# Routing and expert loads of a mixture-of-experts stage: experts taken last to first, weights loaded later, the choice of experts computed in the stage before

## The chip, the cores and the metric

The kernel runs on one core of a Trainium2 chip. The metric is the device time of one execution in microseconds (us), lower is better. TensorE (PE) multiplies matrices, VectorE (DVE), ScalarE (ACT) and GpSimd (POOL) do elementwise work, and SyncE (SP) issues DMA transfers. SP and ACT each feed a hardware DMA queue of their own, GpSimd a software one; all three share 16 DMA engines.

## What is computed

Three stages run one after another. The first is a delta-rule attention over 4 batches, 8 heads, 768 steps and head size 48, whose output is 3072 rows of 384. The second is a dense layer, `relu(x @ w_in)**2 @ w_out`, of inner width 2048. The third is the one that the change touches:

```
def _moe2_ref(x, w_skip, w_gate, w1, w2):
    do_compute = x @ w_skip > 0
    out = x.copy()
    xc = x[do_compute]
    logits = xc @ w_gate                      # 8 experts
    e_idx = np.argmax(logits, axis=1)
    probs = softmax(logits)                   # gate_w: that of e_idx
    for e in range(8):
        mask = e_idx == e
        h = np.maximum(xc[mask] @ w1[e], 0.0) # 384 -> 1024
        y[mask] = gate_w[mask, None] * (h @ w2[e])
    out[do_compute] = xc + y
```

Counted from the reference's inputs, 2169 of the 3072 rows are computed, and the experts 0 to 7 get 68, 31, 460, 265, 870, 127, 217 and 131 of them. In tiles of 128 rows that is 1, 1, 4, 3, 7, 1, 2 and 2 tiles, 21 in all.

## The kernel before

All products are made in a split form: each float32 operand is held as a high and a low part, and three matmuls give one product. The dense stage (`dense`) walks over 6 blocks of 512 tokens. In its idle slots it also splits the weights of the 8 experts and stores the parts in HBM. After the last block comes a tail: PE transposes the last four tiles of 128 rows and computes their 9 scores, ACT copies each tile to `row` (L919), DVE writes the scores to `row` and `logits` (L979, L980), and SP stores each tile twice, to `x2_rows` (input of the experts' gathers) and to `rows_out` (the kernel's output, which the experts overwrite in part), both at L845. SP then waits until these stores have landed (L877), and all engines meet at the end of the block (L761).

The expert stage (`experts`) begins with SP issuing `route_rows` (a table of constants, L1171) and then, at L1175, the four weight parts (w1h, w1l, w2h, w2l, 1.5 MB each, 6 MB an expert) of experts 0 and 1, in one of 3 buffers each. Expert 2 is issued once the first gather has landed. Expert e from 3 on is issued when the expert three before it has finished all its tiles. After each expert's issue SP waits for its transfers and then counts `w_ready` up (L1190). All this stands in one loop over the experts in SP's own order, so nothing overtakes a wait.

Meanwhile DVE works out the routing, a chain in which every instruction waits for the one before: the best expert of each row and `chosen` (L1238 to L1248), then two small PE products for the ranks (L1425, L1426), then ranks, first places, the columns and lanes of a table (L1253 to L1302) that PE sums up (L1431), and the sizes that every engine reads into registers. GpSimd then gathers the rows of a tile (slot) by indirect DMA (L1397), and scatters the results (L1406). The loop over slots on PE is `hT(i), up(i+1), xT(i+2), down(i)`: `xT` (L1448) transposes the gathered rows, `up` is the product with w1, `hT` (L1469) transposes the hidden rows, `down` is the product with w2. `up` waits for `w_ready` of its expert. Slots go by expert, 0 to 7, so that they are slot 0; slot 1; slots 2 to 5; 6 to 8; 9 to 15; 16; 17 and 18; 19 and 20.

Of the kernel before, what the change touches and what calls it, by code (L numbers as in the profile page):

```python
# [11 lines left out]
DM = H * D  # L12
KD = DM // 128
NTOK = B * S
NTILE = NTOK // 128
# [729 lines left out]
BT = 4  # L745
NBLK = NTILE // BT
# [5 lines left out]
def dense(nc, w1, w2, parts1, parts2, cf, x2, out, logits, s_const, early):  # L752
# [8 lines left out]
    with ExitStack() as ctx:  # L761
# [14 lines left out]
        row = sb("row", [128, BT, XW])  # L776
# [7 lines left out]
        rows_out = [[sem(f"{n}_rows{j}") for j in range(BT)] for n in ("x2", "out")]  # L784
# [27 lines left out]
        def _(sp):  # L812
# [20 lines left out]
            def store(tb, before, now):  # L833

                if before is not None:
                    for j in range(BT):
                        pass_e(tb - 1, NE // 2 + j, *before, before if j < 2 else now)
                for j in range(BT):
                    if now is not None:
                        pass_e(tb, j, *now, now)  # L840
                    sp.wait_ge(lg_done, tb * BT - BT + j + 2)
                    at = (tb * BT - BT + j) * 128
                    for n, (dst, w) in enumerate(((x2, XW), (out, DM))):
                        rows = dst[at:at + 128, 0:w] if isinstance(tb, int) else dst[bass.ds(at, 128), 0:w]
                        sp.dma_start(rows, row[:, j, 0:w]).then_inc(rows_out[n][j], 16)  # L845
# [8 lines left out]
            for f in range(RW, NF1):  # L854
                if f == RW:
                    load_e(0, 0, 0)
                    load_e(1, 0, 0)
                sp.wait_ge(wl_done, 2 * (f - RW) + 2)
                early.load_w(sp, f)
                if f >= NE and f % 2 == 0:  # L860
                    pass_e(0, f // 2 - NE // 2, 0, 0, (0, 0))
            sp.wait_ge(early.xT_stored, 16 * 2 * G * NS)
# [12 lines left out]
            for n in range(2):  # L875
                for j in range(BT):
                    sp.wait_ge(rows_out[n][j], 16 * NBLK + 16)  # L877

        @block.scalar
        def _(act):  # L880
# [63 lines left out]
            loop(act, body, lambda tb: [out_T(tb)] + [rows(tb, j) for j in range(BT)])  # L944

        @block.vector
        def _(dve):
# [56 lines left out]

            dve.sem_inc(lg_done, 1)
            dve.wait_ge(s_const, 32)
            nc.vector.tensor_copy(sg[:, :, 0:C], ident.unsqueeze(1).broadcast_to([128, KD, C])).then_inc(eye_done, 1)
            loop(dve, body, lambda tb: [out_T(tb)] + [scores(tb, j) for j in range(BT)])
# [60 lines left out]
F2 = 1024  # L1069
NF2 = F2 // 128  # L1070
BUFS = 3
SLOTS = NTILE + NE
COLS = SLOTS + 3
EMPTY = 4096.0


def route_constants():

    e, n = np.arange(NE), np.arange(NTILE)
    parts = dict(  # L1080
        part=np.zeros(1), order=NE - e, fresh=(np.tile(n, (NE, 1)) > 0).reshape(-1) * 1.0, full=np.where(n > 0, 128.0 * n, -1.0),
        tile32=n - 32.0, lane=np.arange(128), column=np.arange(COLS))
    row = np.concatenate([v.astype(np.float32) for v in parts.values()])
    c = np.tile(row, (128, 1)).astype(np.float32)
    c[:, 0] = np.arange(128)
    at, where = 0, {}
    for k, v in parts.items():
        where[k] = slice(at, at + len(v))
        at += len(v)
    return c, where  # L1090


def experts(nc, x2, parts1, parts2, cf, cr_d, logits, out, s_const):
# [3 lines left out]
    _, where = route_constants()  # L1097
    width = max(s.stop for s in where.values())
    with ExitStack() as ctx:
# [10 lines left out]
        cr = sb("route_rows", [128, width])  # L1110
        cr16 = sb("route_rows16", [128, width], bf16)
        ones = sb("ones", [128, 128])
        top = sb("top", [128, NTILE])
        shifted, expd = sb("shifted", [128, NE]), sb("expd", [128, NE])
        best, gate = sb("best", [128, 1]), sb("gate", [128, 1])
        go = sb("go", [128, NTILE])
        chosen = sb("chosen", [128, NE, NTILE])
# [3 lines left out]
        nt, tend = sb("nt", [128, NE]), sb("tend", [128, NE])  # L1121
        pos, posi = sb("pos", [128, NTILE]), sb("posi", [128, NTILE], i32)
# [20 lines left out]
        cr_loaded = sem("cr_loaded")  # L1143
# [4 lines left out]
        chosen_done, lane_done = sem("chosen_done"), sem("lane_done")  # L1148
# [20 lines left out]
        @block.sync  # L1169
        def _(sp):  # L1170
            sp.dma_start(cr[:], cr_d).then_inc(cr_loaded, 16)  # L1171

            def load(e):
                for dst, src in ((w1h, parts1[0]), (w1l, parts1[1]), (w2h, parts2[0]), (w2l, parts2[1])):
                    sp.dma_start(dst[:, e % BUFS].bitcast(f32), src[e].rearrange("(k p) f -> p k f", p=128)).then_inc(w_loaded[e % BUFS], 16)  # L1175
# [48 lines left out]
        def _(dve):  # L1224
# [8 lines left out]
            def over_e(t):  # L1233
                return t.unsqueeze(2).broadcast_to([128, NTILE, NE])

            lg = logits[:, :, 1:1 + NE]

            link(nc.vector.reduce_max(top[:], lg, axis=AX.X))  # L1238
            link(nc.vector.memset(ones[:], 1.0))
            link(nc.vector.tensor_scalar(go[:], logits[:, :, 0], 0.0, None, ALU.is_gt))  # L1240

            by_tile = chosen[:].rearrange("p e t -> p t e")
            link(nc.vector.tensor_tensor(by_tile, lg, over_e(top[:]), ALU.is_equal))
            dve.wait_ge(cr_loaded, 16)
            link(nc.vector.tensor_tensor(tmp[:], chosen[:], c("order").unsqueeze(2).broadcast_to([128, NE, NTILE]), ALU.mult))
            link(nc.vector.reduce_max(pos[:], tmp[:].rearrange("p e t -> p t e"), axis=AX.X))
            link(nc.vector.tensor_tensor(chosen[:], tmp[:], pos[:].unsqueeze(1).broadcast_to([128, NE, NTILE]), ALU.is_equal))
            nc.vector.tensor_tensor(chosen[:], chosen[:], go[:].unsqueeze(1).broadcast_to([128, NE, NTILE]), ALU.mult).then_inc(chosen_done, 1)  # L1248
            dve.wait_ge(chosen_done, 1)
# [14 lines left out]
            link(nc.vector.tensor_tensor(nt[:], tend[:], nt[:], ALU.subtract))  # L1264
            link(nc.vector.tensor_scalar(nt[:], nt[:], 128.0, None, ALU.mult))
            link(nc.vector.tensor_tensor(rank[:], rank[:], nt[:].unsqueeze(2).broadcast_to([128, NE, NTILE]), ALU.add))
# [3 lines left out]
            link(nc.vector.tensor_scalar(top[:], go[:], -128.0 * 64, 128.0 * 64, ALU.mult, ALU.add))  # L1270
            link(nc.vector.tensor_tensor(posi[:], pos[:], top[:], ALU.add))
# [10 lines left out]
            for half in range(2):  # L1282
# [3 lines left out]

            link(nc.vector.tensor_tensor(owner8[:], c("column").unsqueeze(2).broadcast_to([128, COLS, NE]),
                                         tend[:].unsqueeze(1).broadcast_to([128, COLS, NE]), ALU.is_ge))
# [8 lines left out]
            link(nc.vector.tensor_copy(sizes[:, 1:1 + NE], tend[:]))  # L1297
# [72 lines left out]
        def _(pool):  # L1370
# [6 lines left out]
            pool.sem_inc(row_done, 1)  # L1377
            nc.gpsimd.indirect_dma_start(out[:, :], bass.IndirectOffsetOnAxis(ap=sidx[:, 0:1], axis=0), row[:], None,
# [29 lines left out]

            gather(0)
# [101 lines left out]
def program(nc, kh, vh, qt, bt, w_in, w_out, w_sg, w1, w2, c32, c16, cr, out):  # L1511

    f32, f16 = mybir.dt.float32, mybir.dt.float16
    xT = nc.dram_tensor("x_tiles", (NTILE, DM, 128), f32, kind="Internal").ap()
    x2 = nc.dram_tensor("x2_rows", (NTOK, XW), f32, kind="Internal").ap()
    parts1 = [nc.dram_tensor(f"w1_{n}", (NE, DM, F2), f32, kind="Internal").ap() for n in ("high", "low")]
    parts2 = [nc.dram_tensor(f"w2_{n}", (NE, F2, DM), f32, kind="Internal").ap() for n in ("high", "low")]
    with ExitStack() as ctx:
        cf = ctx.enter_context(nc.sbuf_tensor("cf", [128, 512], f32))
        ch = ctx.enter_context(nc.sbuf_tensor("ch", [128, LEVELS + 2, 128], f16))  # L1520
        logits = ctx.enter_context(nc.sbuf_tensor("logits", [128, NTILE, 1 + NE], f32))
        s_const = ctx.enter_context(nc.semaphore("s_const"))
        with ExitStack() as both:
            early = Handover(nc, both, w_in, w_out, w_sg, xT)
            attention(nc, kh, vh, qt, bt, c32, c16, cf, ch, xT, s_const, early)
            dense(nc, w1, w2, parts1, parts2, cf, x2, out, logits, s_const, early)
        experts(nc, x2, parts1, parts2, cf, cr, logits, out, s_const)
# [21 lines left out]
```

## Time and profile before

| | |
|---|---|
| median of 3 runs | 1017.03 us (1016.94 to 1018.07) |
| profiled execution | 1022.3 us, its span 1020.5 us |
| PE busy | 928.2 us (91%) |
| DVE, ACT, POOL busy | 593.9, 477.6, 259.6 us |
| mean granted TensorE clock | 0.96 |
| DMA | 178.77 MB, mean 175 GB/s |

The profile is of one execution. Its second part cuts the span into 40 slices of 25.5 us with one digit each, the busy share in tenths:

```profile
PE   5799999999998899999999999999941799999996
DVE  6688887888873766445445454454445344544543
DMA  5223333324214796664665755747559896771350
GB/s 149 48 62 92 87 80 68 92 82 95 50 35 126 228 318 223 218 239 173 242 237 199 245 203 205 243 168 246 203 202 386 291 324 226 279 279 37 100 212 13
```

PE is near full everywhere but in slices 29 to 31, from about 740 to 815 us, where the dense stage ends and the expert stage begins. Busy shares are averages; the chain of work that ended last tells what that stretch waits for.

### The profile page before, as it was taken

How to read it: one execution, taken by the hardware profiler on the slowest of the kernel's cores; microseconds unless marked ns; L12 is line 12 of the kernel's file. 1: busy time of each engine (PE TensorE's matmuls, PEld its weight loads, DVE VectorE, ACT ScalarE, POOL GpSimd, SP SyncE). 2: the span in 40 equal slices, each digit the busy share in tenths (PEclk: the TensorE clock that was granted, in tenths of full speed). 3: DMA queues.
4: the chain of work that ended last, by engine and by line, in shares of the span. 5: the costliest groups of instructions: out<-in, count | busy, mean ns of one | idle time of the engine just before them, and what ended most of it. 6: DMA issues, size and time to landing. Idle time of an engine off the chain costs nothing. (4 is left out here: it accounts for less than half of the span.)

```text
span 1020.5 us, 25500 instructions
## 1 busy us (share of the span) xinstructions
PE 928.2 (91%) x9651; PEld 783.7 (77%) x9652; DVE 593.9 (58%) x1205; ACT 477.6 (47%) x850; POOL 259.6 (25%) x250
## 2 busy tenths in 40 slices
PE   5799999999998899999999999999941799999996
PEld 3688877888877688888888888888831688889886
DVE  6688887888873766445445454454445344544543
ACT  3577676677764655434434444344320233333331
POOL 4666665666650000000000000000001123233232
PEclk9899999999998899999999999999975999999998
DMA  5223333324214796664665755747559896771350
GB/s 149 48 62 92 87 80 68 92 82 95 50 35 126 228 318 223 218 239 173 242 237 199 245 203 205 243 168 246 203 202 386 291 324 226 279 279 37 100 212 13
DMA packets 97280, 178.77 MB, mean 175 GB/s; under 512 B 7867, under 2 KB 66547, under 8 KB 97201
## 3 DMA queue, kind: packets, MB, share of 16 engines
q1 hardware_dynamic: 93968, 170.33, 50.2%
q0 software_dynamic: 2944, 6.75, 2.0%
q8 instruction: 59, 0.97, 0.4%
q10 hardware_dynamic: 288, 0.56, 0.2%
q14 instruction: 21, 0.16, 0.1%
HBM read 111.09 MB, written 68.92 MB: 176 GB/s over the span
## 5 line engine op out<-in xcount | busy, mean ns | idle before, releaser
L968 DVE TENSOR_TENSOR g<-r 128x512 f32<-128x512 f32 x96 | 66.4, 692 | 178.1 <-ACT r L906 177.8
L906 ACT ACTIVATE r<-bank_d 128x512 f32<-128x512 f32 x96 | 57.4, 598 | 212.1 <-PE bank_d L1017 212.1
L1015 PE MATMUL bank_d<-xh,wi_l 128*128 128x512 f32 x288 | 115.2, 400 | 4.1 <-DVE wi_l L950 4.1
L1371 POOL MEMSET xg<- 128x393 f32 x1 | 0.4, 427 | 453.0 <-POOLq L761 453.0
L1016 PE MATMUL bank_d<-xl,wi_h 128*128 128x512 f32 x288 | 113.1, 393 | 0.0
L1017 PE MATMUL bank_d<-xh,wi_h 128*128 128x512 f32 x288 | 113.1, 393 | 0.0
L1015 PE MATMUL bank_d<-gh,wo_l 128*128 128x512 f32 x288 | 113.0, 392 | 0.0
L460 DVE TENSOR_TENSOR yh<-bank_a,ch 128x512 f16<-128x512 f32 x144 | 92.5, 684 | 33.8 <-PE bank_a L583 33.7
L1016 PE MATMUL bank_d<-gl,wo_h 128*128 128x512 f32 x288 | 112.2, 390 | 0.0
L1017 PE MATMUL bank_d<-gh,wo_h 128*128 128x512 f32 x288 | 112.2, 389 | 0.0
L331 ACT ACTIVATE P<-bank_a 128x512 f16<-128x512 f32 x120 | 65.4, 596 | 78.4 <-PE bank_a L601 78.1
L440 DVE SCALAR_TENSOR_TENSOR aq<-bank_a,beta,cf 128x256 f32<-128x256 f32 x192 | 79.3, 478 | 21.9 <-PE bank_a L554 21.9
L263 POOL TENSOR_TENSOR ah<-aq,cf 128x1024 f16<-128x1024 f32 x24 | 61.1, 2547 | 87.7 <-DVE aq L440 87.7
L338 ACT ACTIVATE PT<-bank_a 128x512 f16<-128x512 f32 x144 | 79.0, 614 | 0.0
L1015 PEld LDWEIGHTS bank_d<-xh,wi_l 128*128 128x128 f32 x288 | 54.7, 190 | 15.1 <-issue 4.3
L972 DVE TENSOR_TENSOR gl<-g,gh 128x512 fp32r<-128x512 f32 x96 | 65.8, 685 | 0.0
L1015 PEld LDWEIGHTS bank_d<-gh,wo_l 128*128 128x128 f32 x288 | 54.0, 188 | 14.1 <-DVE gl L972 2.8
L962 DVE TENSOR_TENSOR el<-er,eh 128x1024 fp32r<-128x1024 f32 x48 | 58.8, 1225 | 8.3 <-ACT eh L900 8.3
L1017 PEld LDWEIGHTS bank_d<-xh,wi_h 128*128 128x128 f32 x288 | 54.6, 190 | 11.6
L1016 PEld LDWEIGHTS bank_d<-xl,wi_h 128*128 128x128 f32 x288 | 54.8, 190 | 10.8
L1017 PEld LDWEIGHTS bank_d<-gh,wo_h 128*128 128x128 f32 x288 | 54.1, 188 | 11.4
L1016 PEld LDWEIGHTS bank_d<-gl,wo_h 128*128 128x128 f32 x288 | 54.1, 188 | 11.0
(179 smaller groups left out, 2013.7 us busy)
## 6 DMA issues: line engine op xcount, KB each, us to landing
er<-w SPq DMA_DIRECT2D x48, 512.0 KB, 5.1
w_high<-eh SPq DMA_DIRECT2D x48, 512.0 KB, 2.6
w_low<-el SPq DMA_DIRECT2D x48, 512.0 KB, 3.8
w1h<-w_high SPq DMA_DIRECT2D x8, 1536.0 KB, 6.6
w1l<-w_low SPq DMA_DIRECT2D x8, 1536.0 KB, 10.4
w2h<-w_high SPq DMA_DIRECT2D x8, 1536.0 KB, 14.5
w2l<-w_low SPq DMA_DIRECT2D x8, 1536.0 KB, 18.6
x_rows<-row SPq DMA_DIRECT2D x24, 196.5 KB, 3.3
```

The source lines that it names most:

```text
L263: nc.gpsimd.tensor_tensor(heads(ah[:, s % 2], g), heads(aq[:, 0], g), wide(ident, H), ALU.add).then_inc(ah_done, 1)
L331: nc.scalar.activation(even(heads(P[:, s % 2], g), l), packed(g, l), ACT.Copy).then_inc(p_out, 1)
L338: nc.scalar.activation(odd(heads(PT[:, s % 2], g), l), packed(4 + g, l), ACT.Copy).then_inc(pt_out, 1)
L440: last = nc.vector.scalar_tensor_tensor(aq[:, 0:2 + w:1 + w, h, :], bank[:, gram_bank(s, part, hh), 256 * a:256 * a + 256].rearrange("p (k ...
L460: nc.vector.tensor_tensor(even(heads(yh[:, l - 1], g), l), packed(g, l), even(ch[:, l + 1, :].unsqueeze(1), l).broadcast_to([128, H, C // ...
L906: nc.scalar.activation(r[:, f % 2], bank[:, f % 4, :], ACT.Relu).then_inc(r_done, 1)
L962: nc.vector.tensor_tensor(el[:, e % 2], er[:, e % 2], eh[:, e % 2].bitcast(f32), ALU.subtract).then_inc(el_done, 1)
L968: nc.vector.tensor_tensor(g[:, f % 2], r[:, f % 2], r[:, f % 2], ALU.mult).then_inc(g_done, 1)
L972: nc.vector.tensor_tensor(gl[:, f % 4], g[:, f % 2], gh[:, f % 4].bitcast(f32), ALU.subtract).then_inc(gl_done, 1)
L1015: mm(dst, al, bh, start=first, stop=False)
L1016: mm(dst, ah, bl, start=False, stop=False)
L1017: return mm(dst, ah, bh, start=False, stop=last)
```

## The change

It has five parts.

1. DVE computes `chosen` and `go` in the dense stage's tail (`choose`), right after the last scores, and no longer at the start of the expert stage. The table `route_rows` is loaded early in the dense stage for it. At the start of the expert stage DVE only sets `ones`, and PE's first rank product waits for that.
2. Of the last block's eight row stores the four to `rows_out` are issued by ACT, and the four to `x2_rows` stay on SP. SP no longer waits for them to land; GpSimd waits for the `rows_out` ones ahead of its first scatter and for the `x2_rows` ones ahead of its first gather.
3. The experts are taken from the last to the first: turn 0 is expert 7, with tiles 2, 2, 1, 7, 3, 4, 1, 1 in the order of the turns. The first places are counted from the other end; one more small DVE instruction (`stop`) is needed.
4. SP issues only turn 0's weights at the start. Turn 1's, and the w1 parts of turn 2, are issued when the first gather has landed, and the w2 parts of turn 2 after turn 1's have landed.
5. Turn t from 3 on is issued as before, when turn t - 3 has finished its tiles and the loads ahead of it have landed.

```diff
+            def choose():
+                chosen, go = choice.chosen, choice.go
+                lg, by_tile = logits[:, :, 1:1 + NE], chosen[:].rearrange("p e t -> p t e")
+                order = choice.cr[:, choice.where["order"]]
+                dve.wait_ge(lg_done, NTILE + 1)
+                link(nc.vector.reduce_max(top[:], lg, axis=AX.X))
+                link(nc.vector.tensor_scalar(go[:], logits[:, :, 0], 0.0, None, ALU.is_gt))
+                link(nc.vector.tensor_tensor(by_tile, lg, top[:].unsqueeze(2).broadcast_to([128, NTILE, NE]), ALU.is_equal))
+                dve.wait_ge(choice.cr_loaded, 16)
+                link(nc.vector.tensor_tensor(scored[:], chosen[:], order.unsqueeze(2).broadcast_to([128, NE, NTILE]), ALU.mult))
+                link(nc.vector.reduce_max(best[:], scored[:].rearrange("p e t -> p t e"), axis=AX.X))
+                link(nc.vector.tensor_tensor(chosen[:], scored[:], best[:].unsqueeze(1).broadcast_to([128, NE, NTILE]), ALU.is_equal))
+                nc.vector.tensor_tensor(chosen[:], chosen[:], go[:].unsqueeze(1).broadcast_to([128, NE, NTILE]), ALU.mult).then_inc(choice.chosen_done, 1)
...
+            def store_out(j):
+                act.wait_ge(row_done, NTILE - BT + j + 1)
+                at = (NTILE - BT + j) * 128
+                nc.scalar.dma_start(out[at:at + 128, :], row[:, j, 0:DM]).then_inc(rows_out[1][j], 16)
...
-            for n in range(2):
-                for j in range(BT):
-                    sp.wait_ge(rows_out[n][j], 16 * NBLK + 16)
...
-            for e in range(BUFS - 1):
-                load(e)
-            for e in range(NE):
-                if e == BUFS - 1:
-                    sp.wait_ge(gathered, 16)
-                    load(e)
-                if e == BUFS:
-                    sp.wait_ge(routed, 1)
-                if e >= BUFS:
-
-                    sp.wait_ge(y_ready, number(sp, sizei[0:1, e - BUFS + 1:e - BUFS + 2], SLOTS) + 1)
-                    load(e)
-                sp.wait_ge(w_loaded[e % BUFS], 64 * (e // BUFS) + 64)
-                sp.sem_inc(w_ready, 1)
+            up, down = ((w1h, parts1[0]), (w1l, parts1[1])), ((w2h, parts2[0]), (w2l, parts2[1]))
+            load(0, up + down)
+            count(0)
+            sp.wait_ge(gathered, 16)
+            load(1, up + down)
+            load(2, up)
+            count(1)
+            load(2, down)
+            count(2)
+            sp.wait_ge(routed, 1)
+            for turn in range(BUFS, NE):
+                done = NE - turn + BUFS
+                sp.wait_ge(y_ready, number(sp, sizei[0:1, done:done + 1], SLOTS) + 1)
+                load(turn, up + down)
+                count(turn)
...
+            link(nc.vector.tensor_tensor(start[:], tend[:, NE - 1:NE].broadcast_to([128, NE]), tend[:], ALU.subtract))
...
+            link(nc.vector.tensor_tensor(stop[:], start[:], nt[:], ALU.add))
...
+            for j in range(BT):
+                pool.wait_ge(choice.rows_out[1][j], 16 * NBLK + 16)
             nc.gpsimd.indirect_dma_start(out[:, :], bass.IndirectOffsetOnAxis(ap=sidx[:, 0:1], axis=0), row[:], None,
...
+            for j in range(BT):
+                pool.wait_ge(choice.rows_out[0][j], 16 * NBLK + 16)
             gather(0)
...
             pe.wait_ge(chosen_done, 1)
+            pe.wait_ge(step, 1)
```

## Rows read from the trace of the kernel before

**Rows 1.** A window of 20 us: PE, PEld, DVE, ACT, POOL, clock, DMA share, GB/s
```profile
760.00:780.00 20.00, 3.41 (x28) 2.57 (x28) 16.51 (x43) 0.00 (x0) 0.54 (x1) 0.50 1.03 390
```

**Rows 2.** The chain that ended last: start, duration, piece
```profile
761.88 1.01 PE bank_e L1425 x2
...
779.07 0.19 DVE idx L1302
...
781.23 5.79 DMA xg<-x_rows,gidx
...
787.07 0.92 PE bank_e L1448 x3
...
794.65 19.87 DMA w2l<-w_low
```

**Rows 3.** The timeline of PE in the expert stage: start, duration, instruction, idle before
```profile
810.98 1.03 PE L1469 MATMUL bank_e<-cf,hr 128*128 128x128 f32 x8
814.87 0.49 PE L1438 MATMUL bank_e<-w1h,xgTl 128*128 x1 [2.86 <-SPq L1190]
...
825.29 1.04 PE L1469 MATMUL bank_e<-cf,hr 128*128 128x128 f32 x8
...
835.75 1.04 PE L1469 MATMUL bank_e<-cf,hr 128*128 128x128 f32 x8
...
845.39 1.03 PE L1469 MATMUL bank_e<-cf,hr 128*128 128x128 f32 x8
846.18 0.48 PE L1438 MATMUL bank_e<-w1h,xgTl 128*128 x1
```

**Rows 4.** SP's issues: the last row store, then the first transfer of experts' loads
```profile
754.31 0.45 SPq L845 DMA_DIRECT2D rows_out<-row  x1
...
757.89 0.43 SPq L1175 DMA_DIRECT2D w1h<-w_high  x1
...
793.18 0.37 SPq L1175 DMA_DIRECT2D w1h<-w_high  x1
...
815.87 0.38 SPq L1175 DMA_DIRECT2D w1h<-w_high  x1
...
835.98 0.37 SPq L1175 DMA_DIRECT2D w1h<-w_high  x1
...
865.60 0.37 SPq L1175 DMA_DIRECT2D w1h<-w_high  x1
...
895.22 0.37 SPq L1175 DMA_DIRECT2D w1h<-w_high  x1
```

**Rows 5.** The timeline of DVE around the start of the expert stage
```profile
752.87 0.18 DVE L980 TENSOR_REDUCE logits<-bank_d 128x9 f32<-128x27 f32 x1
...
757.53 0.35 DVE L1238 TENSOR_REDUCE top<-logits 128x24 f32<-128x192 f32 x1 [4.49 <-PEq L761]
...
757.98 0.17 DVE L1239 MEMSET ones<- 128x128 f32 x1
...
760.03 0.36 DVE L1245 TENSOR_TENSOR tmp<-chosen,route_rows 128x192 f32<-128x192 f32 x1 [0.99 <-DMA route_rows<-const_route]
```

**Rows 6.** SP's count-ups of w_ready (first and last), and its last waits at L877
```profile
L1190 SPq EVENT_SEMAPHORE  x8: 17/17/17, 776.9 to 983.6; - x8
L877 SPq EVENT_SEMAPHORE  x5: 17/28/28, 756.7 to 757.0; - x5
```

**Rows 7.** The timeline of ACT: its last copy in the tail
```profile
752.24 0.49 ACT L919 ACTIVATE row<-bank_d 128x384 f32<-128x384 f32 x1 [0.21 <-PE bank_d L1052]
```

**Rows 8.** Landing of gathers at 920 to 960 us, and at 797.39: us from issue
```profile
DMA to landing us min/median/max: 3.0/3.2/3.3
...
DMA to landing us min/median/max: 6.6/6.6/6.6
```

**Rows 9.** Landing of the w2l issued at 817.36: KB, us from issue
```profile
w2l<-w_low SPq DMA_DIRECT2D x1, 1536.0 KB, 17.9
```

**Rows 10.** The window behind PE's stop at slot 2, columns as in rows 1
```profile
817.00:820.00 3.00, 3.00 (x8) 2.30 (x8) 0.00 (x0) 0.60 (x1) 0.00 (x0) 0.53 0.98 298
```

More of the change, by code:

```diff
@@ L749, with route_constants, __init__, sb @@
 XW = DM + 1 + NE
-def dense(nc, w1, w2, parts1, parts2, cf, x2, out, logits, s_const, early):
+F2 = 1024
+NF2 = F2 // 128
+BUFS = 3
+SLOTS = NTILE + NE
+COLS = SLOTS + 3
+EMPTY = 4096.0
+def route_constants():
+    e, n = np.arange(NE), np.arange(NTILE)
+    parts = dict(
+        part=np.zeros(1), order=NE - e, fresh=(np.tile(n, (NE, 1)) > 0).reshape(-1) * 1.0, full=np.where(n > 0, 128.0 * n, -1.0),
+        tile32=n - 32.0, lane=np.arange(128), column=np.arange(COLS))
+    row = np.concatenate([v.astype(np.float32) for v in parts.values()])
+    c = np.tile(row, (128, 1)).astype(np.float32)
+    c[:, 0] = np.arange(128)
+    at, where = 0, {}
+    for k, v in parts.items():
+        where[k] = slice(at, at + len(v))
+        at += len(v)
+    return c, where
+class Choice:
+    def __init__(self, nc, ctx, cr_d):
+        def sb(name, shape):
+            return ctx.enter_context(nc.sbuf_tensor(name, shape, mybir.dt.float32))
+        self.cr_d, self.where = cr_d, route_constants()[1]
+        self.cr = sb("route_rows", [128, max(s.stop for s in self.where.values())])
+        self.chosen, self.go, self.row = sb("chosen", [128, NE, NTILE]), sb("go", [128, NTILE]), sb("row", [128, BT, XW])
+        self.cr_loaded, self.choosing, self.chosen_done = (ctx.enter_context(nc.semaphore(n)) for n in ("cr_loaded", "choosing", "chosen_done"))
+        self.rows_out = [[ctx.enter_context(nc.semaphore(f"{n}_rows{j}")) for j in range(BT)] for n in ("x2", "out")]
+def dense(nc, w1, w2, parts1, parts2, cf, x2, out, logits, s_const, early, choice):
     f32, f32r = mybir.dt.float32, mybir.dt.float32r
@@ L783, in dense @@
         yT_done, row_ready, row_done, lg_done, eye_done = (sem(n) for n in ("yT_done", "row_ready", "row_done", "lg_done", "eye_done"))
-        rows_out = [[sem(f"{n}_rows{j}") for j in range(BT)] for n in ("x2", "out")]
+        rows_out = choice.rows_out
         er_loaded, e_stored = [sem(f"er_loaded{i}") for i in range(2)], [sem(f"e_stored{i}") for i in range(2)]
@@ L942, in out_T @@
                 nc.scalar.activation(yT[:, 0, :], bank[:, 4, :], ACT.Copy).then_inc(yT_done, 1)
-            loop(act, body, lambda tb: [out_T(tb)] + [rows(tb, j) for j in range(BT)])
+            def store_out(j):
+                act.wait_ge(row_done, NTILE - BT + j + 1)
+                at = (NTILE - BT + j) * 128
+                nc.scalar.dma_start(out[at:at + 128, :], row[:, j, 0:DM]).then_inc(rows_out[1][j], 16)
+            loop(act, body, lambda tb: [out_T(tb)] + [rows(tb, j) for j in range(BT)] + [store_out(j) for j in range(BT)])
         @block.vector
@@ L1003, in out_T, with link @@
                     nc.vector.tensor_copy(yT[:, k, :], bank[:, 4 + k, :]).then_inc(yT_done, 1)
+            links = [0]
+            def link(ins):
+                links[0] += 1
+                ins.then_inc(choice.choosing, 1)
+                dve.wait_ge(choice.choosing, links[0])
+            def choose():
[11 more added lines that the diff above has]
+                nc.vector.tensor_tensor(chosen[:], chosen[:], go[:].unsqueeze(1).broadcast_to([128, NE, NTILE]), ALU.mult).then_inc(choice.chosen_done, 1)
             dve.sem_inc(lg_done, 1)
@@ L1007, in _ @@
             nc.vector.tensor_copy(sg[:, :, 0:C], ident.unsqueeze(1).broadcast_to([128, KD, C])).then_inc(eye_done, 1)
-            loop(dve, body, lambda tb: [out_T(tb)] + [scores(tb, j) for j in range(BT)])
+            loop(dve, body, lambda tb: [out_T(tb)] + [scores(tb, j) for j in range(BT)] + [choose()])
         @block.tensor
@@ L1065, in _, with experts @@
             loop(pe, body, lambda tb: [rows(tb, j) for j in range(BT)])
[L1069 to L1093, printed above, removed]
+def experts(nc, x2, parts1, parts2, cf, out, s_const, choice):
     f32, f32r, bf16, i32 = mybir.dt.float32, mybir.dt.float32r, mybir.dt.bfloat16, mybir.dt.int32
@@ L1096, in experts @@
     ident, before = cf[:, 0:128], cf[:, 128:256]
-    _, where = route_constants()
-    width = max(s.stop for s in where.values())
+    where, cr, chosen, go, chosen_done = choice.where, choice.cr, choice.chosen, choice.go, choice.chosen_done
+    width = cr.shape[-1]
     with ExitStack() as ctx:
@@ L1121, in experts @@
         nt, tend = sb("nt", [128, NE]), sb("tend", [128, NE])
+        start, start128, stop = sb("first_slot", [128, NE]), sb("first_place", [128, NE]), sb("last_slot", [128, NE])
         pos, posi = sb("pos", [128, NTILE]), sb("posi", [128, NTILE], i32)
@@ L1141, in experts @@
         gidx, sidx = sb("gidx", [128, 1], i32), sb("sidx", [128, 1], i32)
-        cr_loaded = sem("cr_loaded")
         w_loaded = [sem(f"w_loaded{u}") for u in range(BUFS)]
@@ L1296, in _ @@
             link(nc.vector.tensor_copy(sizes[:, 0:1], tend[:, NE - 1:NE]))
-            link(nc.vector.tensor_copy(sizes[:, 1:1 + NE], tend[:]))
+            link(nc.vector.tensor_copy(sizes[:, 1:1 + NE], stop[:]))
             link(nc.vector.tensor_copy(sizei[:], sizes[:]))
@@ L1522, in program @@
         s_const = ctx.enter_context(nc.semaphore("s_const"))
+        choice = Choice(nc, ctx, cr)
         with ExitStack() as both:
@@ L1525, in program @@
             attention(nc, kh, vh, qt, bt, c32, c16, cf, ch, xT, s_const, early)
-            dense(nc, w1, w2, parts1, parts2, cf, x2, out, logits, s_const, early)
-        experts(nc, x2, parts1, parts2, cf, cr, logits, out, s_const)
+            dense(nc, w1, w2, parts1, parts2, cf, x2, out, logits, s_const, early, choice)
+        experts(nc, x2, parts1, parts2, cf, out, s_const, choice)
 def kernel(q, k, v, beta, moe_w_in, moe_w_out, moe2_w_skip, moe2_w_gate, moe2_w1, moe2_w2):
```

46 lines of the change are left out of this document (17 added, 29 removed).

## The prediction, made before the changed kernel was run

> **What bounds the kernel now.** I read the page's slices first. PE is near full except between about 740 and 815 us, so I asked for windows of 20 us there [rows 1]: PE is busy 3.41 us of the one from 760 to 780 with its clock at 0.50 (1.2 GHz), DVE works 16.51 us, and the DMA engines are full at 390 GB/s. Then the chain that ended last [rows 2]: it runs from the routing (PE at 761.88, DVE's last table instruction until 779.26) through the first gather (781.23, 5.79 us to land) to the first transposes at 787.07, and then over a weight transfer that lands at 814.52. The timeline of PE shows the end of that [rows 3]: `up` of slot 2 starts at 814.87, after 2.86 us of idling for SP's count (L1190). From there PE has no large gap to the end. So slot 2, the first tile of the third expert, is the point that fixes the end: three experts' weights must be in by then.
>
> The tiles per expert can be read in SP's issues [rows 4]: 865.60 and 895.22 are the ends of experts 2 and 3, so expert 3 took 29.6 us, 3 tiles of some 9.8. That agrees with the counts from the inputs. In the new order the buffers bear differently: turns 0, 1, 2 have 2, 2 and 1 tiles, so slots 0 to 4 use the first three loads and **slot 5 is the first that needs a fourth load** (turn 3, 7 tiles), where before this was slot 6.
>
> **Part 1, the choice in the tail.** DVE's last score ends at 753.05 and its first routing instruction starts at 757.53 after 4.49 us of idling [rows 5]. The choice took 757.53 to 761.83. Two pieces of it go: the memset (0.20 with its link, it runs at the new start) and the wait for `route_rows` (0.99). That leaves 4.30 - 0.20 - 0.97 = 3.1 us, so `chosen` is ready at 753.08 + 3.1 = 756.2. The early load of `route_rows` costs one more issue of about 0.4 us on SP while SP waits for the attention anyway; I cost it at nothing.
>
> **Part 2, stores on two queues.** SP's last issue was at 754.31 [rows 4] and its last wait for a landing ended at 757.0 [rows 6]; the block's end took 0.5 us more. Now SP is done after its fourth store, near 753.5. ACT's last copy ends at 752.73, then it [rows 7] issues four stores. ACT's price for such an issue isn't shown here; SP's is 0.45 [rows 4], which gives 754.5, and even at twice that ACT ends at 756.3, level with DVE. So the last is DVE, at 756.2. The stage then starts at 756.2 + 0.5 = 756.7 instead of 757.50, a gain of 0.8. If the end of the block still waits for what SP waited for, it is 757.5, a gain of 0; I take 0.8 because nothing else is late. Behind GpSimd's new waits are only its dummy scatter and the first gather; the stores land near 757, the gather is issued 19 us later, so they cost nothing there. The Trainium skill ("DMA: Bandwidth & Descriptors", "Issuing engines are not separate DMA queues") says that issuing from several engines saves only the sequencer's time, since the same 16 DMA engines carry the work. By it the stores land no earlier for being on two queues; the sum here takes no gain from bandwidth either.
>
> **The routing chain.** PE's first rank product comes 0.25 us after the start (memset 0.17 and two hand-overs), at 756.95 against 761.88: 4.9 us earlier. The rest (761.88 to 779.26, 17.4 us [rows 2]) is unchanged except for `stop`, an 8-wide operation, which I price as the memset, 0.17 us plus a link, 0.2 [rows 5]. The table is ready at 756.95 + 17.4 + 0.2 = 774.55. GpSimd took 1.97 us from there to the issue of its gather (779.26 to 781.23), so it is issued at 776.5.
>
> **Part 4 and the first gather.** Before, the gather shared the DMA engines with 12 MB of loads and took 5.79 us. Turn 0's load alone now runs from about 757.1; expert 0's went from 757.89 to the first count at 776.9 [rows 4, 6], 19.0 us, so it lands at 776.1 and the gather has the engines to itself. An undisturbed gather takes 3.0 to 3.3 us [rows 8]. It lands at 776.5 + 3.2 = 779.7 and the first transposes start at 779.8 against 787.07, **7.3 us earlier**.
>
> **What is late next: the loads.** Before, two loads (12 MB) were in by about 793, and one load remained. Now three loads have still to come: two from 779.85 on, and then turn 3's. The price of one, first issue to count: 815.87 to 817.36 + 17.9 = 835.3, 19.4 us [rows 4, 9]; 793.18 to 814.52, 21.3, which shared the engines with the first gathers [rows 2, 4]. Two back to back took 757.89 to 793.1, where SP issues expert 2 on their count, 35.2 [rows 4]. I take 36.7 for turns 1 and 2 because more gathers and scatters fall into them: they land at 816.5 (815 to 820). Turn 3's issue follows 1.35 us later (814.52 to 815.87 was that step), at 817.9. Its other condition, turn 0's two tiles finished, is met at about 814, earlier. With 19.4 it lands at 837.3, and `up` of slot 5 starts 0.35 later (814.52 to 814.87), at **837.6**.
>
> When would PE be there without that wait? Before, from the first transposes to `hT` of slot 1 was 787.07 to 810.98, 23.9 us. I add 0.6, because the second gather now runs against a load and takes up to 6.6 us [rows 8] where it took 4.3: 804.3. The turn 1 weights are in at 801, so there is no stop there. Then three periods of 9.64 (835.75 to 845.39 [rows 3]) with 0.4 for one irregular one, and 0.87 for `hT`: `up` of slot 5 at 834.5. So PE waits about 3 us for the weights.
>
> **The sum.** `up` of slot 5 was at 846.2 [rows 3] and is at 837.6: -8.6 us. The wait of about 3 us has a price beyond itself: after the 2.86 us stop at slot 2 the granted clock of 817 to 820 was 0.53, near the level of 1.2 GHz [rows 10], and the period from 814.87 to 825.29 was 10.42 us where the same work takes 9.64 - 0.87 = 8.77 [rows 3]. That loss of 1.65 was paid before slot 5 and is now paid behind it: -8.6 + 1.65 = -6.95. The last tile now has 68 rows instead of 3 (131 less a full tile), so I give its scatter 0.15 more, a guess that decides nothing. Total **-6.8 us**. All later loads have many tiles of cover (turn 4 is needed seven tiles after turn 3 began), so nothing is lost there. The profiled execution would take 1022.3 - 6.8 = 1015.5; the same difference against the median of 1017.03 gives 1010.2 us.
>
> A rule that speaks against part 4: the Trainium skill ("DMA: Bandwidth & Descriptors", "Rules for kernel authors") advises to issue a DMA early and wait for it late. By it turn 1's load should not be held back by 22 us. The rows say that the held-back load frees the gather (5.8 to 3.2 us) and costs one load of cover; what this is worth is the third rival.
>
> **The rivals.** (a) *Forecast*: a short stop at slot 5, 1008 to 1012.5. (b) *The loads are just in time.* If turns 1 and 2 take 35.2 and turn 3 is issued 0.7 later, as 835.3 to 835.98 was [rows 4, 9], with 19.4 the weights are there at 835.15 and `up` of slot 5 goes at 835.5, against 834.5 without the wait. The stop is 1 us and the clock holds: -10.7 + 0.15, 1006.5 us. For it: the load of 19.4 had gathers and scatters beside it too. Against: the 21.3 us load just where gathers began. (c) *The loads become the bound and the end comes later than before.* `up` of slot 5 would have to start after 846.2 - 1.65 = 844.5, 64.7 us after 779.85. Three loads at 21.3 and two hand-overs of 1.35 make 66.7, that is 1017.03 + 2.0 = 1019.0. It decides if the loads do not overlap at their seams and all meet gathers; the back-to-back pair of 35.2 speaks against it. Between (a) and (c) lies a result within 0.2% (2 us), from 62.7 us of loading on. (d) *The choice hides nothing*: the stage starts at 757.5 as before because of some end-of-block work, which costs 0.8 of the gain, 1011.0; and the gather is slow for another reason than the loads, up to 5.8 us, which moves everything by 2.6 more, 1013.6.
>
> **How the numbers follow.** The chances: (a) 0.5, (b) 0.23, (d) 0.12, within 2 us of before (slow loads) 0.09, (c) 0.06. The median of this kernel can be told from no change at about 0.2%, 2 us. Faster 0.85, same 0.09, slower 0.06. The likeliest is 1010.2. The range takes in (b) with 1.5 us to spare, as two or three small terms could each add a few tenths, and (d): 1004.5 to 1014.5, leaving out (c) and most of the slow-load case.
>
> **What would show it.** Right: PE's first L1425 product near 757 and DVE's idle time before the choice gone; the first transposes near 779.8; the first gather landing in 3 to 3.3 us; an idle gap of PE ahead of the first `up` of turn 3, near 835 to 838, ended by SP's count, with the clock at 1.2 GHz behind it. Wrong: the first transposes after 783 (then the barrier or the gather was misjudged), a stop at slot 2 or 4 (then turns 1 or 2 are late), no stop at slot 5 (rival b), or a stop over 7 us there (rival c). It would also be wrong if stretches that the change does not touch, the attention or the dense loop up to 750 us, take another time.

## The result and the profile after

| | before | after |
|---|---|---|
| median of 20 runs | 1017.8 us (1015.43 to 1023.64) | 1014.97 us (1010.33 to 1020.26) |
| ratio to the kernel before, 95% interval | | 0.9965 [0.9953, 0.9977] |
| profiled execution, its span | 1022.3 us, 1020.5 us | 1015.68 us, 1013.9 us |

By the ratio in the table the change makes the kernel 3.6 us faster (2.3 to 4.8), about half of the 6.8 us that were forecast (the two medians lie 2.8 us apart); 1014.97 lies half a microsecond above the range. The two spans differ by 6.6 us, near the forecast, but that is chance: 1.75 us of it stand ahead of the tail, where nothing was changed. In all the traces below the dense stage's tail begins anywhere from 746.6 to 751.3 us. So every time from here on is also given as R+, counted from ScalarE's first copy of a row tile in the tail (750.13 before and 748.38 after; [rows 7] shows the last of its four copies). From there to the end the kernel before took 270.4 us and the changed one 265.5.

The timeline of the changed kernel at the start of the expert stage, VectorE and PE (start, duration, instruction, idle before):

```profile
751.12 0.18 DVE L1024 TENSOR_REDUCE logits<-bank_d 128x9 f32<-128x27 f32 x1
751.33 0.35 DVE L1062 TENSOR_REDUCE top<-logits 128x24 f32<-128x192 f32 x1
...
754.77 0.17 DVE L1275 MEMSET ones<- 128x128 f32 x1 [0.38 <-PEq L799]
...
755.04 0.98 PE L1457 MATMUL bank_e<-chosen,cf 128*128 128x192 f32 x2 [4.58 <-DVE ones L1275]
```

This answers to [rows 5]: the 4.49 us in which VectorE waited for the block's end are filled with the choice. The first rank product starts at R+6.66, where it was at R+11.75.

The timeline of PE in the changed kernel, at its expert stage (answers to [rows 3]):

```profile
777.86 0.90 PE L1480 MATMUL bank_e<-cf,xg 128*128 128x128 f32 x3 [7.98 <-DMA xg<-x_rows,gidx]
...
794.19 0.55 PE L1480 MATMUL bank_e<-cf,xg 128*128 128x128 f32 x3 [1.11 <-DMA xg<-x_rows,gidx]
...
799.42 1.03 PE L1501 MATMUL bank_e<-cf,hr 128*128 128x128 f32 x8
...
829.01 1.03 PE L1501 MATMUL bank_e<-cf,hr 128*128 128x128 f32 x8
838.59 0.79 PE L1470 MATMUL bank_e<-w1h,xgTl 128*128 x1 [8.54 <-SPq L1216]
...
850.15 1.03 PE L1501 MATMUL bank_e<-cf,hr 128*128 128x128 f32 x8
```

The first transposes are at R+29.48 (before R+36.94). The stop ahead of slot 5 is there, ended by SP's count (L1216), and it is 8.54 us long. From its end to the next `hT` it takes 11.56 us, for work that takes 8.8 elsewhere.

The chain that ended last in the changed kernel shows what the stop waits for (answers to [rows 2]):

```profile
774.72 3.10 DMA xg<-x_rows,gidx
...
779.31 19.38 DMA w2l<-w_low
...
799.17 17.08 DMA w2l<-w_low
...
817.28 0.38 SPq L1212
...
818.75 19.57 DMA w2l<-w_low
838.59 0.79 PE bank_e L1470
```

The gather lands in 3.10 us. Then three loads follow each other: turn 1's last part lands at 798.7, turn 2's at 816.25, and after a hand-over of 1.0 us turn 3 is issued at 817.28 and lands at 838.3. In the page's account the chain's share of DMA doubled:

```profile
PE 16%; DMA 6%; DVE 2%; issue 1%; SPq 0%; POOL 0%; POOLq 0%; DVEq 0%
```

Before it was 3%. The windows behind the stop give the granted clock (the third number from the right; columns as in [rows 1]):

```profile
838.00:841.00 3.00, 2.41 (x6) 1.94 (x7) 0.00 (x0) 0.00 (x0) 0.00 (x0) 0.50 0.38 35
841.00:844.00 3.00, 3.00 (x9) 2.33 (x8) 0.00 (x0) 0.60 (x1) 0.00 (x0) 0.50 0.92 369
844.00:847.00 3.00, 3.00 (x16) 2.60 (x15) 1.09 (x5) 0.82 (x2) 0.00 (x0) 0.89 1.02 421
```

PE begins `up` at the 1.2 GHz level (0.50), to which its clock fell while it stood (1.00 in the window 831 to 834, 0.50 from 835 to 838), and stays there for about 6 us. That is the 2.8 us by which 11.56 exceeds 8.8.

### The profile page after: what moved, and what is told of

The parts are those of the page before. It is cut to its first block and busy times, and to the rows that moved or that the text cites. A ratio compares the mean times of both kernels' runs of the same rounds, so it can differ in the third digit from the quotient of the medians.

```text
span 1013.9 us, 25501 instructions
## 1 busy us (share of the span) xinstructions
PE 923.3 (91%) x9651; PEld 779.1 (77%) x9652; DVE 594.2 (59%) x1206; ACT 477.3 (47%) x850; POOL 260.2 (26%) x250
## 5 line engine op out<-in xcount | busy, mean ns | idle before, releaser
L1470 PE MATMUL bank_e<-w1h,xgTl 128*128 x132 | 56.0, 424 | 11.1 <-SPq L1216 8.5
```

The source lines that it names most:

```text
L1470: mm(dst, al, bh, start=first, stop=False)
```

## The experiments

Each was timed against the kernel before in runs on the same chip; to compare two versions I set their ratios against each other, 0.1% being 1 us. Where the intervals of two versions overlap, the stretch from R to the end of their traces (265.5 and 265.2 us in the changed kernel) is the second witness. Theory L: from the first gather on, the row of three loads fixes when slot 5 starts. Rivals: the time of the first gather fixes the end; the routing is hidden by the loads; the order of the experts does not matter. All are edits of the changed kernel but two, which are named as such.

**Loads as before, in the new order.**

```diff
             load(0, up + down)
+            load(1, up + down)
             count(0)
+            count(1)
             sp.wait_ge(gathered, 16)
-            load(1, up + down)
-            load(2, up)
-            count(1)
-            load(2, down)
+            load(2, up + down)
             count(2)
```

> The changed kernel with its weights loaded as before: turns 0 and 1 at the start, turn 2 on the first gather, the rest as it is. Theory L (the row of loads from the first gather to turn 3's landing sets when slot 5 starts): the first gather takes 5.8 us instead of 3.1, so the first transposes come 2.7 later, but turns 0 and 1 are in 35 us after the start, turn 2 some 21 us later and turn 3 is issued near 58 us after the start of the stage instead of 62.6. The stop of 8.5 us at slot 5 shrinks to about 1 and the slow clock behind it goes: 5 to 8 us faster than the changed kernel. Rival G (the time of the first gather sets the end, the loads are only a small wait): 2.7 us slower than the changed kernel. Rival S (the seams: the two cancel): within 1 us of it.

Measured: 1011.52 us, ratio 0.9934 [0.9911, 0.9958], some 3 us faster than the changed kernel. The two intervals overlap; R to end is 261.3 us, 4 less. The timeline of PE:

```profile
780.25 0.90 PE L1479 MATMUL bank_e<-cf,xg 128*128 128x128 f32 x3 [10.89 <-DMA xg<-x_rows,gidx]
...
799.76 0.69 PE L1479 MATMUL bank_e<-cf,xg 128*128 128x128 f32 x3 [3.97 <-DMA xg<-x_rows,gidx]
```

The first transposes are 2.4 us later, as expected, and PE never waits for weights, so rival G falls. The gain is smaller than 5 to 8 us because the third gather (slot 2's) now lands so late that PE stops 3.97 us for it where it was 1.11; that I had not counted. The Trainium skill ("DMA: Bandwidth & Descriptors", "Rules for kernel authors") advises to issue a DMA early and wait for it late; here the early load is worth 3 us net, with 2.4 and 2.9 us paid back at two gathers.

**w1 and w2 parts counted apart.** Nothing is loaded otherwise; turns 0 to 2 likewise.

```diff
+            def count_up(turn):
+                sp.wait_ge(w_loaded[turn % BUFS], 32 * (turn // BUFS) + 32)
+                sp.sem_inc(w_ready, 1)
+            def count_down(turn):
+                sp.wait_ge(w2_loaded[turn % BUFS], 32 * (turn // BUFS) + 32)
+                sp.sem_inc(w2_ready, 1)
...
             def down(i):
-                b = number(pe, meta[0:1, 1, bass.ds(i, 1)], BUFS - 1)
+                e, b = slot(i)
+                pe.wait_ge(w2_ready, e + 1)
```

> The changed kernel, but SP counts the w1 parts and the w2 parts of a turn separately: `up` waits for w1 only, `down` for w2. Loads and their order are the same. Theory L: turn 3's w1 parts land some 11.3 us after its issue instead of 21.0, just ahead of the moment at which PE reaches slot 5, and its w2 parts land 5 us before `down` of slot 5 wants them. The stop of 8.5 us and the 2.8 us lost to the slow clock behind it both go: about 10.5 us faster than the changed kernel, some 1004.5 us. If the stop at slot 5 were something else than the wait for the weights' last part (rival B: turn 0's buffer comes free too late), nothing would change. One more register read per slot in `down` may cost 0 to 0.1 us each, 0 to 2 us in all.

Measured: 1013.35 us, ratio 0.9945 [0.9927, 0.9963], about 2 us faster than the changed kernel instead of 10.5 (R to end is 262.7 us). The stop at slot 5 is gone, so it was the wait for the last part and no late buffer. But PE's waits now contain this row (releaser, us in total, times, longest):

```profile
PE bank_e L1487 <- issue: 8.8, 8, 1.4
```

In the changed kernel the same row has 2.8 us in 5 gaps. I had priced the second register read in `down` at 0 to 2 us in all.

**The same, without the read on PE.** `down` is as in the changed kernel; ScalarE waits in its place.

```diff
             with act.Fori(0, n) as i:
+                act.wait_ge(w2_ready, number(act, meta[0:1, 0, bass.ds(i, 1)], NE - 1) + 1)
                 h_high(i)
```

> two_counts without its extra register read on PE: ScalarE, which has slack, reads the turn of the slot and waits for the w2 parts ahead of `hTh`, on which `down` depends. In two_counts the stop at slot 5 was gone, but PE idled 8.8 us for its own sequencer (8 gaps of up to 1.4 us ahead of `down`) where the changed kernel has 2.8 us. Theory Q (the second register read per slot costs that): the gaps ahead of `down` fall back to some 0.4 us each and the kernel is 5 to 6 us faster than two_counts, some 1008 us, 7 us faster than the changed kernel. Rival F (the gaps come from transfers beside it or from where the code lies): no change against two_counts.

Measured: **1007.74 us, ratio 0.9901 [0.9873, 0.9928]**, 10 us faster than the kernel before and 6.5 faster than the changed one. R to end is 258.5 us. The gaps are back to

```profile
PE bank_e L1488 <- issue: 3.4, 7, 1.2
```

so theory Q holds: 5.4 us of gaps went, and 4.4 us of time by the ratios (4.2 from R to the end). The read on PE and the wait on its value were taken out together; which of the two cost it no run separates. This version beats both kernels.

**The same with early loads.**

> counts_act with the weights of turns 0 and 1 loaded at the start and turn 2 on the first gather, as in early_loads. Once no stop for weights is left, what the later loads buy is seen by itself. Theory L: the first gather takes 5.8 us instead of 3.1 (2.4 later at the first transposes), and the third gather meets a load too (a stop of 4.0 instead of 1.1 us in early_loads), so it is 4 to 5 us slower than counts_act. Rival (later loads are worth nothing in any setting): the same as counts_act.

Measured: 1011.47 us, ratio 0.9934 [0.9915, 0.9952], 3.3 us slower than counts_act (3.2 from R to the end, 261.7 against 258.5 us). PE's transposes:

```profile
782.59 0.90 PE L1498 MATMUL bank_e<-cf,xg 128*128 128x128 f32 x3 [10.95 <-DMA xg<-x_rows,gidx]
...
801.80 0.55 PE L1498 MATMUL bank_e<-cf,xg 128*128 128x128 f32 x3 [3.52 <-DMA xg<-x_rows,gidx]
```

The third gather stops PE for 3.52 us against 2.64 in counts_act, and the first transposes come at R+32.46 against R+29.49. So the later loads of the change are worth about 3.3 us, once no `up` waits for a whole load, and cost 3 us as long as one does: the gather's gain is real, the split of the counts decides whether it reaches the end. The advice to issue early holds in the one setting and not in the other.

**The same counts in the kernel before.** w1 and w2 counted apart, ScalarE waiting for w2, in the order and with the loads of before.

```diff
-                sp.wait_ge(w_loaded[e % BUFS], 64 * (e // BUFS) + 64)
+                sp.wait_ge(w_loaded[e % BUFS], 32 * (e // BUFS) + 32)
                 sp.sem_inc(w_ready, 1)
+                sp.wait_ge(w2_loaded[e % BUFS], 32 * (e // BUFS) + 32)
+                sp.sem_inc(w2_ready, 1)
```

> The kernel before with the one edit of counts_act (w1 and w2 parts counted apart, ScalarE waits for w2). It tells whether that edit needs the change. Theory L: before, slot 2 waited 2.9 us (1.5 in the second trace) for expert 2's last part; its w1 parts land 10 us earlier, so the stop goes and with it the slow clock that followed it in one of the two traces: 1.5 to 4.5 us faster than the kernel before, some 1015 us, and 7 us slower than counts_act, because the first transposes stay 7.4 us later. Rival (the change's gain and the edit's are the same gain): within 2 us of counts_act.

Measured: 1014.15 us, ratio 0.9963 [0.9949, 0.9978]: as much as the whole change. Slot 2's stop is gone, R to end is 264.9 us. It stays 6.2 us behind counts_act, and its first transposes are at R+37.34 against R+29.49. So with no stop in either kernel the change is worth 6.2 us, most of the 7.5 us that it gains at the first gather; in the changed kernel itself about half of that was given back at slot 5.

**The choice back in the expert stage.** The seven instructions of `choose` move from the end of VectorE's tail to behind the memset of `ones`.

```diff
-            loop(dve, body, lambda tb: [out_T(tb)] + [scores(tb, j) for j in range(BT)] + [choose()])
+            loop(dve, body, lambda tb: [out_T(tb)] + [scores(tb, j) for j in range(BT)])
```

> The changed kernel with the choice of experts back at the start of the expert stage (route_rows still loaded early). Theory L: the stage then starts about 1.1 us earlier, since DVE is no longer last at the end of the dense block, and the routing chain is 3.1 us longer, so the first gather lands about 2 us later and with it every load and slot 5: 2 us slower than the changed kernel. Rival R (the loads run for themselves and hide the routing): no change, or 1 us faster as turn 0's load starts earlier. Rival P (the choice in the tail is worth all of its 4.3 us): 4 us slower.

Measured: 1015.86 us, ratio 0.9977 [0.9957, 0.9997], 1.2 us slower than the changed kernel, the intervals overlapping; the trace is clearer. The stage begins 1.2 us earlier (VectorE's memset at R+5.21 against R+6.39), the first transposes are at R+31.45 against R+29.48, and `up` of slot 5 starts at R+91.7 against R+90.2. Of the 2.0 us at the first gather 1.5 are left at slot 5 and 1.3 at the end (R to end is 266.8 us), so rival R falls.

**The old order with the late loads.**

```diff
-                    sp.dma_start(dst[:, turn % BUFS].bitcast(f32), src[NE - 1 - turn].rearrange("(k p) f -> p k f", p=128)).then_inc(w_loaded[turn % BUFS], 16)
+                    sp.dma_start(dst[:, turn % BUFS].bitcast(f32), src[turn].rearrange("(k p) f -> p k f", p=128)).then_inc(w_loaded[turn % BUFS], 16)
...
-            link(nc.vector.tensor_tensor(start[:], tend[:, NE - 1:NE].broadcast_to([128, NE]), tend[:], ALU.subtract))
+            link(nc.vector.tensor_tensor(start[:], tend[:], nt[:], ALU.subtract))
...
-                done = NE - turn + BUFS
+                done = turn - BUFS + 1
```

> The changed kernel with the experts in the order 0 to 7 again, loads as late as in the changed kernel. Tiles by turn are then 1, 1, 4, 3, 7, 1, 2, 2. Theory L: slot 2 needs turn 2, which is counted at about 816.3 on the changed kernel's trace, so PE stops 16 us there and none at slot 5 or 6; the end comes about 7 us later than in the changed kernel, 3 to 5 us later than in the kernel before. Rival O (the order does not matter, only that three loads follow the first gather): within 1 us of the changed kernel.

Measured: 1022.03 us, ratio 1.0043 [1.0025, 1.0061], 8 us slower than the changed kernel. PE's timeline has the stop split in two, since with tiles 1, 1, 4 slot 1 too needs a load that is still under way, which I had overlooked:

```profile
795.18 0.79 PE L1470 MATMUL bank_e<-w1h,xgTl 128*128 x1 [9.73 <-SPq L1216]
...
813.64 0.79 PE L1470 MATMUL bank_e<-w1h,xgTl 128*128 x1 [7.23 <-SPq L1216]
```

Sum 17 us, with 16 expected. So on these inputs the late loads live on the new order; it comes from the counts of these inputs (2, 2, 1 tiles instead of 1, 1, 4), and other inputs could turn it round.

**All eight stores on SP, with SP's wait for their landing.** The choice stays in the tail.

```diff
-                        if n and at_end(tb):
-                            continue
...
+            for n in range(2):
+                for j in range(BT):
+                    sp.wait_ge(rows_out[n][j], 16 * NBLK + 16)
```

> The changed kernel with all eight last row stores on SP again and SP waiting for them to land at the end of the dense block; the choice stays in VectorE's tail. Theory T (the block ends with its last engine): the stores land some 6.9 us after ScalarE's first tail copy, VectorE is done at 6.0, so the expert stage begins about 1 us later, the first gather lands 1 us later and so does everything behind it: 1 us slower than the changed kernel. Rival: nothing, as the loads hide it; rival: up to 4 us slower, if the choice gained only together with this part.

Measured: 1015.78 us, ratio 0.9983 [0.9969, 0.9996], 1.8 us slower than the changed kernel by the ratios, with 1 expected; the intervals overlap. VectorE now idles 1.57 us for the block's end where it had 0.38:

```profile
757.14 0.17 DVE L1271 MEMSET ones<- 128x128 f32 x1 [1.57 <-PEq L799]
```

The stage starts at R+7.58 instead of R+6.39, 1.2 us later. SP's last store, and `up` of slot 5:

```profile
753.74 0.46 SPq L884 DMA_DIRECT2D rows_out<-row  x1
...
839.37 0.49 PE L1466 MATMUL bank_e<-w1h,xgTl 128*128 x1 [1.98 <-SPq L1212]
```

SP has issued its eight stores by R+4.6, before VectorE ends the choice (R+6.0), so what delays the stage is the wait for their landing. The row of the Trainium skill weighed in the prediction ("DMA: Bandwidth & Descriptors", "Issuing engines are not separate DMA queues") promises only issue time from a second issuing engine. In this trace the issue time was not last, so by these times the second queue itself brought nothing at the block's end, and leaving out the wait brought 1.2 us. Whether these 1.2 us reach the end is not shown: turn 3's load takes 19.75 us here instead of 21.0, `up` of slot 5 starts at R+89.8 as in the changed kernel's second trace, and R to end is 264.5 us, shorter than in both traces of the changed kernel.

**No scatter in the slot loop.**

```diff
-                nc.gpsimd.tensor_copy(sidx[:], column(i)).then_inc(sidx_done, 1)
+                nc.gpsimd.tensor_copy(sidx[:], nowhere[:, bass.ds(i, 1)]).then_inc(sidx_done, 1)
```

> The changed kernel with every scatter in the slot loop sent to an index beyond the rows, so that no result of an expert is written (left out: the expert results in the output; all else stays). One look at what lengthens the loads. In ten traces a load of 6 MB took 18.7 to 19.5 us with one or two indirect transfers beside it and 20 to 21 with four. Theory I (the rows of gathers and scatters beside it lengthen a load): turn 3's load takes about 20 us instead of 21.1 and the stop at slot 5 is 1 us shorter or more. Rival H (the indirect rows do nothing; what lengthens it is where it reads): 21.1 again.

Its single execution took 1014.03 us. The DMA view of turn 3's load (issued at 816.8) shows its last part, and the bytes of the software queue beside it, which were 0.74 MB in the changed kernel:

```profile
q0 software_dynamic: 256, 0.40, 5.7%
...
w2l<-w_low SPq DMA_DIRECT2D x1, 1536.0 KB, 18.9
```

The load takes 20.4 us instead of 21.0, and the later ones 19.3 to 19.5 instead of 19.5 to 20.1. PE's stop ahead of slot 5 is 4.58 us instead of 8.54, of which only a part is the load's; PE itself came 2.4 us later, at R+84.1 instead of R+81.7. Theory I is borne out in sign by the later loads, which are all 0.2 to 0.8 us shorter. For turn 3's alone it is weak: with 0.74 MB beside it that load took 20.6 to 21.1 us in five traces, and 19.75 with 0.60 MB in one_queue. So the scattered rows are not the whole difference between 19.4 and 21.0; what the rest is was not tried.

**Both kernels once more, unchanged.**

> The kernel before, unchanged, for a second trace. Its first profiled execution took 1022.3 us, 4.5 above its median of 1017.8. If the expert stage is what varies, the stretch from the first tail copy of ScalarE to the end is 266 to 269 us here instead of 270.4, with shorter loads ahead of slot 2. If the stages ahead vary and the expert stage does not, it is 270 to 271 us and only the start of the tail (750.1 us) moves.

> The changed kernel, unchanged, for a second trace. The first had the stretch from the first tail copy of ScalarE to the end at 265.5 us with a stop of 8.5 us ahead of the first up of turn 3. If loads set it, the stop is there again within 1.5 us, and the stretch is 264.5 to 266.5 us.

Measured: 1017.48 and 1015.25 us. The changed kernel repeats itself: R to end is 265.2 us, with a stop of

```profile
837.95 0.79 PE L1470 MATMUL bank_e<-w1h,xgTl 128*128 x1 [7.22 <-SPq L1216]
```

The kernel before doesn't. Its stretch is 268.1 us instead of 270.4, though the loads ahead of slot 2 are the same within 0.1 us (21.4 us for expert 2). Most of the difference is PE's clock behind the stop: in the timeline and the windows of the second trace of the kernel before,

```profile
812.23 0.50 PE L1438 MATMUL bank_e<-w1h,xgTl 128*128 x1 [1.54 <-SPq L1190]
```

```profile
812.00:815.00 3.00, 2.77 (x12) 2.29 (x13) 1.51 (x4) 0.57 (x2) 0.54 (x1) 1.00 0.36 61
815.00:818.00 3.00, 3.00 (x18) 2.64 (x17) 1.19 (x5) 1.16 (x3) 0.00 (x0) 1.00 0.95 356
```

where [rows 10] had 0.53. After 1.54 us of standing the clock stayed at 2.4 GHz, and slot 2 took 8.88 us to the next `hT`, not 10.42. That is 1.5 of the 2.3 us.

## Why the prediction was half right

The direction, the mechanism (a stop for turn 3's weights at slot 5, ended by SP, the clock at 1.2 GHz behind it) and the gain at the first gather were as forecast; the size of the stop and the base of the subtraction were not. By its steps, in R+ (a forecast at time t is R + t - 750.13):

| step | forecast | changed kernel, two traces |
|---|---|---|
| first rank product | 6.8 | 6.66, 6.66 |
| first gather, issue to landing | 3.2 us | 3.10, 3.22 |
| first transposes | 29.7 | 29.48, 29.29 |
| turns 1 and 2 loaded, from the gather | 36.7 us | 38.4, 38.2 |
| from there to turn 3's issue | 1.35 us | 1.0, 1.0 |
| turn 3's load | 19.4 us | 21.0, 21.0 |
| PE ready for `up` of slot 5 | 84.4 | 81.7, 82.6 |
| `up` of slot 5 | 87.5 | 90.2, 89.8 |
| the stop | 3 us | 8.54, 7.22 |
| lost to the clock behind it | 1.65 us | 2.8, 2.7 |

**Parts 1 and 2 and the gather** are right: 7.3 us earlier forecast, 7.5 measured. late_choice and one_queue give the two shares at the start their sizes, 1.9 and 1.2 us. The second is the wait left out and not the second queue. One reading was loose: the first gather of before didn't share the engines with 12 MB, as expert 0's 6 MB were in at 776.9 and it was issued at 781.23; it met expert 1's load alone.

**The loads were mis-sized**, and this is the step that failed first. "I take 36.7 for turns 1 and 2" and "with 19.4 it lands" are some 1.6 us too short each. The 19.4 was the shortest load issued in the slot loop; my own rows had 21.3 for the load that meets the first gathers, and in the page the median issue-to-landing of w2l, 18.6, already says 20.1 for a whole load. The load of 19.4 had 0.29 MB of gathered and scattered rows beside it, turn 3's had 0.74. Together 3 us, of which the shorter hand-over gave 0.35 back. Why turn 3's took 21.0 stays open beyond the share of the scattered rows.

**PE came earlier than forecast**, by 2.7 and 1.8 us, which bought nothing but a longer stop. The forecast was taken from a trace in which `down` of slot 0 ran partly at 1.2 GHz (granted clock 0.70 from 805 to 808); in the changed kernel it did not (1.00 from 784 to 802).

**The clock was booked wrongly twice.** The loss behind the stop is 2.8 us after 7 to 8.5 us of standing, not 1.65 as after 2.86 us. And "that loss of 1.65 was paid before slot 5" credited the kernel before with a cost that its second trace does not have. That trace, at 1017.48 us, is near the median of 1017.8; the first, on which the whole sum was made, was 4.5 us above it. I put the difference between 1022.3 and the median down as an offset that cancels. It did not: 2.3 us of it lay in the expert stage, 1.7 of them ahead of `up` of slot 5, the very term from which I subtracted.

The account closes so, against the second trace of before: `up` of slot 5 there at R+94.3, after at R+89.8, -4.5 us; the clock behind the stop, +2.7, less 0.3 that the period before took above 8.8: -2.1 at the next `hT`; the rest to the end brings it to 268.1 - 265.2 = -2.9. Against the first it is -4.9. The measured -3.6 lies between. What made the last 0.8 us after slot 5 I have not separated.

**The rivals.** (b), no stop, is what counts_act shows when `up` waits for half a load, but not this kernel. (c), the loads as the bound and the end later than before, was nearer than I was in the price of turn 3's load, 21.3 against 21.0 measured, but further off in the sum: from the first gather to turn 3's landing it has 66.7 us, the forecast 57.5 and the changed kernel 60.5, since the pair of turns 1 and 2 took 38.4 and not 42.6. It needs `up` of slot 5 after R+94.3 less 2.7, R+91.6, against the second trace: the changed kernel is 1.4 to 1.8 us from no gain at that slot. I gave a result within 2 us 0.09 for slow loads; that was too little. (d) is refuted by the first three lines of the table.

The advice to issue early and wait late, which I cited against part 4, was the more useful line than I made of it: in the kernel as changed, undoing part 4 gains 3 us.

## What to carry to other kernels

When a wait is taken off a path, price what becomes late next from the typical row of the new surroundings, not from the best one, and ask whether the profiled execution is a typical one: a second trace of the unchanged kernel differed by 2.3 us in the very stage that I summed, a third of the forecast. Where a consumer waits for a group of transfers, count the parts that it needs first by themselves: this small edit was worth 3.8 us in the old kernel, 6.5 in the new, and made the late loads pay. Let the wait be done by an engine that has slack.

## What the runs showed that I had not expected

- One more register read per slot on PE ahead of `down`, with the wait on its value, cost about 4.4 us over 21 slots: the gaps before `down` were up to 1.4 us where one read leaves 0.4.
- The granted clock held at 1.00 after PE stood for 1.54 us, in another trace it fell to 0.53 behind 2.86 us, in one_queue to 0.50 (840 to 843) behind 1.98 us, and behind 7.2 and 8.5 us PE worked for about 6 us at 0.50 and lost 2.7 to 2.8 us. The Trainium skill ("TensorE: Matmul & The Clock Gate", "Part 1: The HAM clock gate (the "warmup" mystery)") calls the slow level the default, which activity releases; these rows agree. The length of the stop alone doesn't decide it: behind the third gather PE stood 2.64 us in counts_act and 2.65 in late_choice, and the clock was then 0.64 (798 to 801) in the one and held at 1.00 (800 to 806) in the other.
- The same program enters the tail of its dense stage anywhere from 746.6 to 751.3 us after its first instruction. The changes under study are smaller than that, so only distances from a common event compare.
- A load of 6 MB took 18.7 to 19.5 us with one indirect transfer beside it and 19.4 to 21.4 with four or five, which carry only 0.4 to 1.0 MB.
